# Expert rows loaded one expert ahead, attention loads and engines reordered, and the state products put on four array quarters, in a linear-attention, MoE and MLP kernel

## The diff under test

It has these parts.

1. `load_xg(e)` moves from POOL to the SP queue, into the order raw1(e), raw2(e), xg(e+1), raw_in(e). It waits for the buffer's transposes and for DVE's `read_meta`, which copies the row numbers into a table of their own (`ids`, one slot for each expert) and makes the gate. It does not wait for any scatter. `send_y` takes its row numbers from `ids`. `read_meta(e + 1)` takes the place that `find_gate(e)` had.
2. The first expert's `raw1` and `raw2` are issued after the loads of steps 9 and 10, not behind the last load; ACT's first parts of their split go from steps 8 to 10 to steps 9 to 11, and `sum_exp(C - 2)` goes ahead of `w2_split_hi(0, 0)`.
3. `send_x(n - 5)` in step n becomes `send_x(n - 6)`.
4. The load of u goes ahead of the first `tm_in`; the wait for it moves behind the first POOL product. DVE builds the table's powers interleaved with the table, scales step 0 before it makes the late weights (`y_t`), and scales step 1 before the first diagonal.
5. In odd pairs of heads the two heads swap lanes in r, k and w. So the state products of two pairs use four (row half, column half) quarters of the array where they used two, and the output goes to two accumulator banks (4 and 5) in turn. The swapped table for k is made by eight matmuls with parts of the identity in place of four transposes. Bank 3 takes the update in place of bank 4; the memset covers three banks.

The diff, cut:

```diff
+            def load_xg(e):
+                if e == 1:
+                    sp.wait_ge(x_sent_a, 16 * NA)
+                    sp.wait_ge(x_sent_b, 16 * NA)
+                else:
+                    if e == 2:
+                        sp.wait_ge(half_turned, 2)
+                    else:
+                        sp.wait_ge(xg_turned, e - 2)
+                    sp.wait_ge(ids_done, e)
+                    sp.wait_ge(gate_added, e)
+                sp.dma_start(xg[e % 2][:, :, :], slots_of[e, 0:MAIN, :].rearrange("(m p) n -> p m n", p=P)
+                             ).then_inc(ld_xg[e % 2], 16)
...
             load_dm(0)
+            sp.dma_start(u_bc[:, :], u_row[0, :].partition_broadcast(P)).then_inc(s_u, 16)
             load_tm(0)
             load_dm(1)
-            sp.dma_start(u_bc[:, :], u_row[0, :].partition_broadcast(P)).then_inc(s_u, 16)
...
-            load_raw1(0)
-            load_raw2(0)
+                if n == NT - 3:
+                    load_raw1(0)
+                if n == NT - 2:
+                    load_raw2(0)
             load_half(0)
             load_in(0)
             load_half(1)
+            load_xg(1)
             for e in range(1, E):
                 load_raw1(e)
                 load_raw2(e)
+                if e + 1 < E:
+                    load_xg(e + 1)
                 load_in(e)
...
-                if n >= 5:
-                    send_x(n - 5)
-            for n in range(NT - 5, NT):
+                if n >= 6:
+                    send_x(n - 6)
+            for n in range(NT - 6, NT):
                 send_x(n)
...
-                    out_offset=bass.IndirectOffsetOnAxis(ap=xg[e % 2][:, m, D:D + 1].bitcast(I32), axis=0),
+                    out_offset=bass.IndirectOffsetOnAxis(ap=ids[:, e, m:m + 1], axis=0),
...
-            def load_xg(e):
-
-                if e == 1:
-                    pool.wait_ge(x_sent_a, 16 * NA)
-                    pool.wait_ge(x_sent_b, 16 * NA)
-                else:
-                    for m in range(2):
-                        pool.wait_ge(y_sent[m], 16 * (e - 1))
...
-                nc.scalar.activation(y_t[:, :, :], ps[0:PD, 5, :].rearrange("p (a t) -> p a t", t=P),
+                nc.scalar.activation(y_t[:, :, :].rearrange("p (j q) t -> p q j t", q=2),
+                                     ps[0:PD, 4:6, 0:2 * P].rearrange("p q (j t) -> p q j t", t=P),
...
-                if 8 <= n < 8 + DC:
-                    w1_split_hi(0, n - 8)
+                if n >= NT - DC:
+                    w1_split_hi(0, n - (NT - DC))
             weigh_v(NT - 1)
+            sum_exp(C - 2)
             w2_split_hi(0, 0)
...
+            def read_meta(e, ms, count):
+
+                nc.vector.tensor_copy(ids[:, e, ms], xg[e % 2][:, ms, D].bitcast(I32)).then_inc(ids_done, 1)
+                nc.vector.tensor_scalar(gate_sum[:, e, ms], xg[e % 2][:, ms, D + 1], 1e-9, None, ALU.add
...
             scale_rk(0)
+            late_weights()
+            scale_rk(1)
...
-                last_t = nc.tensor.transpose(ps[:, 0, a * P:a * P + PD], y_t[:, a, :], ident[0:PD, 0:PD])
+                for h in range(2):
+                    lanes = side(rows_of(a, h))
+                    last_t = mm(ps[:, 0, a * P + HALF * h:a * P + HALF * h + DH], y_t[:, a, :], ident[0:PD, lanes],
+                                start=True, stop=True)
...
-                            mm(ps[side(h), 5, a * P:(a + 1) * P], state[b][c % 2][side(h), a, :],
-                               rk_sc[b][side(h), 0, a, :], start=a == 0, stop=False, skip_group_check=True)
+                            lanes = side(rows_of(a, h))
+                            mm(ps[side(h), y_bank(a), a // 2 * P:(a // 2 + 1) * P], state[b][c % 2][lanes, a, :],
+                               rk_sc[b][lanes, 0, a, :], start=a < 2, stop=False, skip_group_check=True)
```

More of the change, by code:

```diff
@@ L216, in half_bank, with rows_of, y_bank, half_xt_bank @@
         return (6, 7)[g] if m == 0 else (0, 1)[g]
+    def rows_of(a, h):
+        return h ^ (a % 2)
+    def y_bank(a):
+        return 4 + a % 2
+    def half_xt_bank(m):
+        return 3 if m == 0 else 6
     def turn_bank(n):
-        return 4 if n == NT - 1 else 7
+        return 6 if n == NT - 1 else 7
     def out_bank(e, m):
@@ L493, in _ @@
                 with sp.Fori(0, B) as b:
-                    with sp.Fori(0, PAIRS) as a:
-                        for h in range(2):
+                    with sp.Fori(0, PAIRS // 2) as a2:
+                        for q, h in ((0, 0), (0, 1), (1, 0), (1, 1)):
+                            a, lane = a2 * 2 + q, HALF * rows_of(q, h)
                             head = (b * PAIRS + a) * 2 + h
@@ L507, in _ @@
                                 sp.wait_ge(slow_step, 5 * i + 1)
-                                row = bass.ds(h * HALF + d, 1)
+                                row = bass.ds(lane + d, 1)
                                 rows = rk_dm.rearrange("(c b) p x a t -> x p a b c t", b=B)
@@ L817, in _ @@
             move_lg(NT - 2)
-            sum_exp(C - 2)
             move_xt(NT - 1)
@@ L1258, in _ @@
                 with dve.Fori(0, B) as b:
-                    with dve.Fori(0, PAIRS) as a:
-                        for h in range(2):
+                    with dve.Fori(0, PAIRS // 2) as a2:
+                        for q, h in ((0, 0), (0, 1), (1, 0), (1, 1)):
+                            a = a2 * 2 + q
                             head = (b * PAIRS + a) * 2 + h
@@ L1386, in scores @@
                     for h in range(2):
-                        i = mm(ps[:, h, a * P:(a + 1) * P], rk_sc[n % 2][side(h), 1, a, :],
-                               rk_sc[n % 2][side(h), 0, a, :], start=True, stop=True)
+                        lanes = side(rows_of(a, h))
+                        i = mm(ps[:, rows_of(a, h), a * P:(a + 1) * P], rk_sc[n % 2][lanes, 1, a, :],
+                               rk_sc[n % 2][lanes, 0, a, :], start=True, stop=True)
                 i.then_inc(scores_done, 1)
@@ L1417, in outputs @@
                         cols = slice((2 * a + h) * DH, (2 * a + h + 1) * DH)
-                        i = mm(ps[side(h), 5, a * P:(a + 1) * P], tm_in[n % NIN][:, 2, cols], score[b][:, h, a, :],
-                               start=c == 0 and a == 0, stop=a == PAIRS - 1, skip_group_check=True)
+                        i = mm(ps[side(h), y_bank(a), a // 2 * P:(a // 2 + 1) * P], tm_in[n % NIN][:, 2, cols],
+                               score[b][:, rows_of(a, h), a, :], start=c == 0 and a < 2, stop=a >= PAIRS - 2, skip_group_check=True)
                 i.then_inc(y_done, 1)
@@ L1760 @@
     by_lane[:, :DH] = w.reshape(H // 2, 2, DH).transpose(1, 2, 0)
+    by_lane[:, :, 1::2] = by_lane[::-1, :, 1::2].copy()
     layouts["rk_dm"] = np.ascontiguousarray(np.stack([by_channel(r), by_channel(k)], 2))
```

93 lines of the change are left out of this document (45 added, 48 removed).

## The program it belongs to

```python
# 1: linear attention with a decaying state, batch 2, 8 heads, 768 steps, 48 channels
for t in range(S):
    cur = einsum('bhd,bhe->bhde', u * k_t, v_t)
    y[t] = einsum('bhd,bhde->bhe', r_t, state + cur)
    state = w * state + einsum('bhd,bhe->bhde', k_t, v_t)
# 2: mixture of experts: 1536 rows of 384, 8 experts, hidden 1024
e = argmax(x @ w_gate)                  # one expert per row, gate weight = its probability
disp[e, pos] = x[i]                     # at most `capacity` rows per expert
h = maximum(disp[e] @ w1[e], 0); y = h @ w2[e]
out[i] = gate_w[i] * y[expert(i), pos(i)]
# 3: MLP on 1536 rows: 384 -> 2048 -> 384
h = x @ w_in; out = (h * clip(h + 3, 0, 6) / 6) @ w_out
```

## Baseline

| what | us |
|---|---|
| median of three runs | 483.77 |
| the profiled execution | 485.81 |
| its span in the trace | 484.0 |
| PE busy | 435.7 (90%) |
| DVE busy | 248.8 (51%) |
| ACT busy | 212.4 (44%) |
| POOL busy | 81.0 (17%) |

### One profiled run, no edit

The page is one execution under the profiler, slowest core; times in us unless marked ns, Lnnn a source line. Parts: engine busy times, 40 slices in busy tenths (PEclk is TensorE's granted clock), DMA queues, the critical chain, the costliest instruction groups (busy, mean ns, idle before and its releaser), DMA issues.

```text
span 484.0 us, 7374 instructions
## 1 busy us (share of the span) xinstructions
PE 435.7 (90%) x2798; PEld 373.5 (77%) x2798; DVE 248.8 (51%) x491; ACT 212.4 (44%) x481; POOL 81.0 (17%) x92
## 2 busy tenths in 40 slices
PE   5799859988897978889799899999999999999994
PEld 2688748767797978879797778888788887788883
DVE  6887855555777666465655742334322233332222
ACT  1466335725556555455554732224422224322221
POOL 4977931330110212011010000000000000000000
PEclk9899786999999999899999999999999999999998
DMA  8999691163666545656564420000100000100001
GB/s 232 273 316 304 210 336 67 66 226 129 228 241 205 203 163 201 203 179 223 198 231 153 130 79 0 1 0 0 66 1 0 0 1 21 46 1 1 0 0 69
DMA packets 27577, 60.55 MB, mean 125 GB/s; under 512 B 2333, under 2 KB 17720, under 8 KB 27538
## 3 DMA queue, kind: packets, MB, share of 16 engines
q1 hardware_dynamic: 24962, 52.53, 33.0%
q0 software_dynamic: 2576, 7.50, 4.4%
HBM read 49.77 MB, written 11.04 MB: 126 GB/s over the span
## 4 chain that ended last, share of the span: by engine, by line
PE 63%; DMA 16%; POOL 6%; issue 5%; DVE 4%; ACT 3%; SPq 0%; POOLq 0%; ACTq 0%
PE ps L1482 18%; PE ps L1484 18%; PE ps L1483 18%; DMA y_dram<-y_sb,xg 7%; DMA xg<-xs_dram 5%; PE ps L1509 3%; POOL rk L604 2%; POOL rku L608 2%; DMA raw<-in_w 2%; PE ps L1545 1%; DMA u_bc<-in_u_row 1%; ACT dv L712 1%; POOL kt_sc L597 1%; DMA x_stage<-y_dram 1%; ACT y_sb L780 1%
## 5 line engine op out<-in xcount | busy, mean ns | idle before, releaser
L1213 DVE SCALAR_TENSOR_TENSOR u_sb<-t_sb,ps 128x512 f32<-128x512 f32 x48 | 32.9, 687 | 121.9 <-ACT t_sb L876 121.8
L876 ACT ACTIVATE t_sb<-ps,three 128x512 f32<-128x512 f32 x48 | 33.0, 688 | 117.3 <-PE ps L1484 117.2
L1482 PE MATMUL ps<-h_hi,w_hi 128*128 128x512 f32 x144 | 57.5, 399 | 0.9 <-DVE h_lo L1219 0.8
L1484 PE MATMUL ps<-h_hi,w_lo 128*128 128x512 f32 x144 | 56.8, 395 | 0.0
L1482 PE MATMUL ps<-x_hi,win_hi 128*128 128x512 f32 x144 | 56.7, 394 | 0.0
L1483 PE MATMUL ps<-x_lo,win_hi 128*128 128x512 f32 x144 | 56.3, 391 | 0.0
L1484 PE MATMUL ps<-x_hi,win_lo 128*128 128x512 f32 x144 | 56.2, 390 | 0.0
L1483 PE MATMUL ps<-h_lo,w_hi 128*128 128x512 f32 x144 | 56.0, 389 | 0.0
L1482 PE MATMUL ps<-w_hi,h_hi 128*128 128x384 f32 x128 | 46.2, 361 | 1.8 <-DVE h_lo L1094 1.7
L1483 PE MATMUL ps<-w_lo,h_hi 128*128 128x384 f32 x128 | 45.0, 352 | 0.0
L1484 PE MATMUL ps<-w_hi,h_lo 128*128 128x384 f32 x128 | 45.0, 351 | 0.0
(11 more groups left out here) (140 smaller groups left out, 826.9 us busy)
## 6 DMA issues: line engine op xcount, KB each, us to landing
raw<-in_w SPq DMA_DIRECT2D x16, 1536.0 KB, 8.5
tm_in<-in_krv_tm SPq DMA_DIRECT2D x12, 576.0 KB, 8.2
dm_in<-in_rk_dm SPq DMA_DIRECT2D x12, 448.0 KB, 9.6
xs_dram<-fill SPq DMA_DIRECT2D x2, 1544.0 KB, 9.9
raw_in<-in_w_in SPq DMA_DIRECT2D x8, 384.0 KB, 3.0
raw<-in_w_out SPq DMA_DIRECT2D x2, 1536.0 KB, 8.9
xg<-xs_dram POOLq DMA_DIRECT2D x7, 386.0 KB, 3.6
x_stage<-y_dram SPq DMA_DIRECT2D x3, 768.0 KB, 4.6
```

The source lines that it names most:

```text
L876: nc.scalar.activation(t_sb[n % 2][:, :], ps[:, 3 + n % 3, :], ACT.Relu, bias=three[:, 0:1]).then_inc(t_done, 1)
L1213: nc.vector.scalar_tensor_tensor(out=u_sb[n % 2][:, :], in0=t_sb[n % 2][:, :], scalar=6.0, in1=ps[:, 3 + n % 3, :], op0=ALU.min, op1=ALU.m ...
L1482: mm(o, a_hi, b_hi, start=first, stop=False)
L1484: return mm(o, a_lo, b_hi, start=False, stop=last)
```

## Timing with the edit

The edit saved 4.1% of the run time.

The changed kernel takes 461.92 us (median of four, 460.49 to 463.56) where the kernel before, run beside it, took 482.58. The ratio is 0.959, 95% interval 0.954 to 0.964: 4.1% faster. The forecast was 446.5 us with a range of 438 to 461: the sign is right, the size is not, and the result lies 0.9 us outside the range. Some executions ran disturbed, at a lower clock: they count in the medians but not in the ratios, and since the profiled ones of send_first2 and best2_no_swap were among them, nothing is read from the traces of these two. The profiled execution of the changed kernel took 460.62 us with a span of 458.9, so the span lost 25.1 us where I had forecast 37.5.

What follows compares the result with a forecast made beforehand. It took PE's row waits to bound the experts, loads the attention, and PE the untouched MLP. Span 484.0 - 23.5 (experts) - 14 (attention) = 446.5 us, which it gave as the forecast time; range 438 to 461 us.

Steps and rivals of the forecast that it cites:

- Experts: Six whole-expert passes: loading the next expert's rows earlier removes PE's waits and the lower clock behind them, saving 23.5 us.
- The first rival: Experts limited by weight transfers: passes of 19.8 us lose 13 of the 23.5 us, total 459 us; chance 12%.
- Attention: Parts 2 to 5: the last y moves from 89.44 to 75.3 us, saving 14 us.
- the loads set the floor: Attention: transfers limit it; without a hole in the stream the last `tm_in` lands at about 67.3 us.
- one of the signs of being wrong: End of the attention: POOL or DVE waiting beyond 70 us for the last `tm_in` would show the forecast wrong.
- The first term: Attention: remaining 4.1 MB of loads take 12.3 us, so the last `tm_in` lands at about 67.3 us.
- The second term: From the last `tm_in` to the last y: POOL products, reduction, ACT's dv, y and hand-overs, ending at 75.3 us.
- The hole from 50 to 89.44 us: Late attention, DMA share 0.53, clock 0.78: POOL stood 3.15 us, ACT 5.68 us for weights issued behind all loads.
- Lane swap: Rival in the attention: scores and state products go single-file, 9 of the 14 us lost, 456 to 461 us; chance 12%.
- Start: First scores: no wait for the diagonal but a 2.3 us k table; taken as 0, bounds -2 to +2 us.
- 203 us of PE: MLP, from 281 to 484 us: PE at 0.99 of its clock, 203 us, untouched by the change.
- the attention term's low end: Attention saves only 5 us if the lane swap makes PE slower.

Runs made afterwards that it cites:

- send_first2: Changed kernel with the row scatters of token tiles 4 and 5 put ahead of POOL's last products; 459.66 us.
- best2_no_swap: Changed kernel with two scatters early, PE's turn of expert 0's first rows behind the last outputs, lanes not swapped (k table by four transposes); 461.91 us.
- p1_only: Kernel before with part 1 alone (earlier loads of the expert rows and what they need), attention untouched; 462.48 us.
- raw_tail: Changed kernel with expert 0's weights loaded behind all attention loads and ACT's roundings of them placed later; 462.59 us.
- p1_act2: Same kernel as p1_act, measured again on another chip; 452.93 us.
- half_late: Changed kernel with PE's turn of expert 0's first rows moved behind the outputs of step 11 and the turn of step 10; 460.71 us.
- table4: Changed kernel with the k table of the unswapped head pairs made by one transpose each instead of matmuls; 460.50 us.
- u_late: Changed kernel with the load of u put back behind the first two dm_in and the first tm_in; 461.36 us.
- no_swap: Changed kernel without the lane swap: state products on two quarters, k table by four transposes; 463.12 us.
- less_v: Changed kernel with the v third of tm_in left out of the loads from step 4 on, old values used; 457.92 us.
- best2: Changed kernel with two scatters early, PE's turn of expert 0's first rows behind the last outputs, unswapped pairs' table by one transpose each; 459.50 us.
- act_late: Changed kernel with ACT's three roundings of expert 0's first weight a step or more later, its load left in place; 462.06 us.
- Runs 2, 3 and 7: The runs half_late, table4 and raw_tail, each against the changed kernel; 460.71, 460.50 and 462.59 us.
- p1_act: Kernel before with the earlier row loads alone plus ACT's roundings of expert 0's weights (w1, first of w2) later; 454.99 us.
- order_clean: Changed kernel with lanes not swapped, expert 0's weights loaded last, ACT's roundings late, PE's turn of the first rows behind the last outputs; 462.84 us.

## Afterwards

### Why the prediction was right or wrong

**Experts: right, in size and in mechanism.** Forecast 23.5 us, measured 24.3. Passes of 17.48 us (17.5 to 17.7 forecast), no wait for the rows, clock 1.00, DMA share 0.69 (0.72 forecast). The first rival, passes held up by weight transfers, did not happen. p1_only shows that this part alone carries the measured gain of the change.

**Attention: wrong, and this is nearly the whole error of the span.** The span missed by 12.4 us (458.9 for 446.5), of which this term is 11.8. Forecast 14 us at the last y, measured 2.5 (2.2 at the start of the experts' stage). Even these 2.5 are not clearly the work of parts 2 to 5, since p1_only, without them, has its last y 2.2 us earlier too. The failed step is "the loads set the floor", with its sum from the last `tm_in` at 67.3 to the last y at 75.3. It is one of the signs of being wrong that the prediction named: POOL waited beyond 70 us for the last `tm_in`. Both terms were off. POOL could use the last `tm_in` at 72.82 instead of 67.3: 5.5 us. From there to the last y it was 14.1 us instead of 8.0: 6.1 us. Together 11.6, which is 86.91 - 75.3.

The first term: the last `tm_in` was issued only at 58.88, behind both weights in the queue and behind a `dm_in` whose issue alone took 4.78 us. It served POOL 12.9 us after its issue was over (59.89), where 8.2 was the median before. That agrees with the rule that I had weighed, that a queue's descriptors are consumed in ring order (the Trainium skill, DMA: Bandwidth & Descriptors, Queues, rings and completion order). With the weights issued last (raw_tail) POOL has it at 65.77, in the old order at 64.56 (p1_act2). But having the load early was not enough. With POOL's product 7 us earlier the last y moved by 2.0 us (raw_tail). Where POOL does wait for this load the last y follows its product by 13.0 to 14.6 us in all eight traces (changed, half_late, table4, u_late, no_swap, less_v, best2, act_late); I had drawn 8.0.

The second term had left out what stands ahead of `dv` in ACT's own order. I had let ACT's eight `dv` instructions follow the reduction at once. In the changed kernel the reduction of step 11 starts at 75.19, and `dv` of step 11 at 82.53 (first a line of DVE, then three of ACT):

```profile
75.19 0.55 DVE L1025 TENSOR_REDUCE diag<-rku 128x8 f32<-128x384 f32 x1 [1.58 <-POOL rku L645]
```

```profile
81.50 0.18 ACT L755 ACTIVATE lg_sb<-ps 128x8 f32<-128x8 f32 x1 [1.59 <-PE ps L1477]
81.58 1.05 ACT L768 ACTIVATE w_hi<-raw 128x1024 fp32r<-128x1024 f32 x1
82.53 1.90 ACT L735 ACTIVATE dv<-tm_in,diag 128x48 f32<-128x48 f32 x8
```

ACT first moves the y of step 10, which comes 2.08 us late for a reason that the profile puts down as remote, then waits 1.59 us for that step's logits, then rounds a weight. So from the start of POOL's product to the end of `dv` it is 11.6 us, where I had 4.5; behind `dv` it is 2.5 us, where I had 3.5. That adds up to the 6.1.

Removing ACT's part alone would not have given this back, since PE's way to the last outputs ends as late: the last y waits another 1.54 us for them. In act_late, where `dv` of step 11 starts 2.8 us earlier (79.75), the last y comes only 1.4 us earlier and waits 2.43 us for PE. Two things lie on PE's way. The turn of expert 0's first rows stands ahead of them in PE's order; its load waits for six scatters, and the last two stand behind POOL's product for the last `tm_in`. I had written that the row scatter one step later "removes" a wait and had not asked what then waits for the sixth one. And the clock was 0.50 from 80 to 84 us, at which the products of step 11 take 1.11 and 1.93 us.

How much ACT's order, the turn and the clock weigh is not shown. In changed, table4, less_v and raw_tail the last y follows the issue of the rows' load by 7.1 to 7.8 us (from 79.41, 77.74, 77.19 and 77.57). But with the turn out of the way (half_late) the last y still stands 13.0 us behind POOL's product, and ACT goes to it without a pause. Runs 2, 3 and 7 each took one thing away; in each the last y came about 2 us earlier and the time moved by less than can be told, and 2 us are within what one kernel's traces differ by. In table4 and raw_tail the wait for the rows had grown (4.09 and 3.49 us where it was 1.62).

Nor was the old order bound by loads where I thought so. In p1_act2, with loads of the same size, its steps are 5.4 us, PE is busy 9.77 of 10 us from 50 to 60 and DVE 9.58. The engines set that pace, with DMA share 0.86. The hole from 50 to 89.44 us, which I had put down to transfers issued too late, was for the most part ACT's 5.68 us and the clock behind it. Removing ACT's wait, by moving four instructions, brought the last y from 87.25 (p1_only) to 83.05 in one trace and 78.71 in the other. The time confirms it: a ratio of 0.943 and 0.937 where p1_only has 0.956. The two traces differ by 4.3 us, with the clock at 0.70 from 50 to 60 us in the first and 1.00 in the second.

**Lane swap: the rival fell; the products are faster, the time is not.** The scores kept their pace and 16 state products take 0.59 us instead of 1.00. The Trainium skill's TensorEngine Tiling (Array Packing), Key Properties (tiles operate independently) agrees with this, at 0.59 us. The Trainium skill's TensorE: Matmul & The Clock Gate, Part 3: Packing small matmuls, has a condition on row groups by which I had the scores slower; they were not. A step of the new order takes 5.0 us (68.59 to 73.59, from scores to scores) against 5.3 to 5.4 of the old. Neither no_swap nor best2_no_swap can be told from its partner in the time.

**Start: mis-sized.** I took 0 with bounds of 2 us either way. The first scores came 4.0 us later, outside these bounds. The sixteen table products took 3.44 us at a lower clock (2.01 us at full clock in raw_tail), near the 2.3 I had worked out; the rest is the lower clock and what stood behind it. "Since the loads are saturated" did not hide it: in table4 the first scores are 3.3 us earlier and the last ones 2.1.

**The rest.** Behind the last matmul it took 1.4 us more, forecast 0; of "203 us of PE" 7.1 were this end without PE, and I had not looked at it apart. The cause stays open. The profiled execution took 1.7 us more than its span (1.8 in the forecast), but it lay 1.3 us below the median where I had taken 2.0 above it. That is 3.0 us of the 15.4 by which the median missed, a matter of which execution was profiled. (The prediction's own sum gives 448.3 - 2.0 = 446.3, not 446.5.) The range was too narrow because the attention term's low end, 5 us, came from one mishap only.

**Left open.** Why the new order is granted the lower clock more often (order_clean in five executions of six, p1_act and p1_act2 in three of twelve). Both orders have gaps in PE's work before a step (PE busy 1.15 of the two us from 40 in the changed kernel, 1.17 of the two us from 46 in p1_act2); behind the first the clock fell to 0.50, behind the second it did not. Nor do I know what ACT's wait of 2.08 us is, or what lengthens the end behind the last matmul. The clock's share is read from where the two traces part, not from a run that held it fixed.

### What to carry to other kernels

Before a change with several parts is costed part by part, ask which single part removes a wait on the chain: here one load moved, and four roundings moved in the old order, beat five parts by 2%. A step that "waits for the last transfer" gives the time of the end only if everything behind it is counted, above all what each engine still has to do first in its own order; take the measured distance from such a transfer to the end (here 13.0 to 14.6 us), not a sum of instructions (8). A mean clock is no measure of what the clock costs: it counts stretches in which the engine is idle; go by where the traces part. And one trace of a kernel is one execution: here two traces of the same kernel had their last y 4.3 us apart. And where the clock falls behind gaps, a gain of 2 to 4 us can vanish a few us later: read the distance to a later mark too, not only the mark that was to move.

### What the runs showed of the hardware

- Time and clock go together over executions of one kernel: the old order with the roundings late took 450.39 us at 0.990, 453.01 at 0.983 and 459.03 at 0.969.
- Sixteen products of 48x48 weights with 48x128 take 0.59 us on four quarters of the array and 1.00 us on two, from their start to the next group's, at full clock.
- Issuing one load of 448 KB held the queue of SP for 4.78 us (at 53.93), when two loads of weights were ahead; its eleven others of the same kind took 0.4 to 1.6 us.
- Six products of 128x512 took 2.76 us at a granted clock of 0.50 (best2, at 90.55) and 1.57 us at 1.00 (changed, at 91.71).
